# Seven-product pairs in the last block of a second MLP

### Which function is being tuned?

```python
def _moe_ref(x, w_in, w_out):            # w_in 512 x 2048
    h = x @ w_in
    r = np.maximum(h, 0.0)
    g = r * r
    return (g @ w_out).astype(np.float32)

def _moe2_ref(x, w_gate, w_val, w_out):  # w_gate, w_val 512 x 1536
    gate = 1.0 / (1.0 + np.exp(-(x @ w_gate)))
    val = x @ w_val
    return (gate * val @ w_out).astype(np.float32)

def reference(**kwargs):
    attn_out = _attn_ref(...)
    x = attn_out.transpose(0, 2, 1, 3).reshape(B * S, H * D)
    x = _moe_ref(x=x, ...)
    return _moe2_ref(x=x, ...)
```

### What does the change do?

Pairs 0 to 3 of the second MLP's last block take their down projection in seven products. Their hidden values are gated by GpSimd instead of VectorE, and the tile sums are kept in the first half of the buffer of the token differences. The sums of the second down weights are formed by GpSimd and ScalarE during the block before, in the buffers of the raw weights, and stored. The weights of the first two such pairs are fetched at their own first unit, where before they were fetched behind the down projection two pairs ahead. The whole last block now gives its results with features in the partitions, eight of 384 columns for a plain pair instead of six of 512, and the host turns that part of the output. The diff, cut:

```diff
     OPS = 7
-    SEVENS = (0, 6, 4)
-    SUMMED = max(SEVENS)
+    SEVENS = (0, 6, 4, 0, 0, 4)
+    SUMMED = max(SEVENS[:NB])
+    SUMMED2 = SEVENS[-1]
+    TURNED = 2 * NB - 1
     assert 2 * D == P and DF == P and TILES == 9 and KC == 4 and DM == 512 and NB * TB == TOKENS
...
     dn_kept = nc.dram_tensor("dn_kept", [PREP_DN, P, 4 * DM], F32, kind="Internal").ap()
-    sum_kept = nc.dram_tensor("sum_kept", [SUMMED, P, 2, 2, DM], F32, kind="Internal").ap()
+    sum_kept = nc.dram_tensor("sum_kept", [SUMMED + SUMMED2, P, 2, 2, DM], F32, kind="Internal").ap()
...
+        def hidden(q):
+            return hid[:, units_of(q)[-1] % 3]
...
-            return hid[:, (q - 1) % 3]
+            return hid[:, (q - 1) % 3] if q < Q2 else x_diff[:, 0:2].rearrange("p i k c -> p (i k) c")
+        def sums_of(k):
+            if k < SUMMED:
+                return t_sums, t_tops
+            return (a_raw[:, i].rearrange("p (a b) c -> p a (b c)", a=2) for i in range(2))
...
-            h, t = hid[:, q % 3], hidden_sums(q)
+            h, t = hidden(q), hidden_sums(q)
             return (h[:, 0, :], t[:, 1, :], h[:, 3, :], t[:, 0, :], t[:, 2, :], h[:, 1, :], t[:, 3, :])[i]
...
-            return 0 <= q < Q2 and q % PAIRS[0] < SEVENS[q // PAIRS[0]]
+            if not 0 <= q < QS:
+                return False
+            blk, p, pairs = block_of(q)
+            return p < SEVENS[blk]
...
-            return (2 * OPS - YN) * sevens(q) + (YN * q if q <= Q2 else YN * Q2 + ON * (q - Q2))
+            return sum(2 * OPS if seven(n) else results(n) for n in range(q))
+        def results(q):
+            return YN if q < Q2 or block_of(q)[0] == TURNED else ON
+        def turned(q):
+            return results(q) == YN
+        def summed_beside(n):
+            q = pair_of(n) - Q2 - (NB - 2) * PAIRS[1]
+            k = {0: 0, **{j + 1: j for j in range(1, SUMMED2)}}.get(q) if n >= U2 else None
+            return None if k is None else SUMMED + k
...
                 if seven(q - 2) and not seven(q - 1) and j == 0:
-                    pool.wait_ge(c_set, 3 * seven_blocks(q // PAIRS[0] + 1))
+                    pool.wait_ge(c_set, 3 * seven_blocks(block_of(q)[0] + 1))
                 nc.gpsimd.tensor_tensor(g_split[:, q % 2, 1, at, :], hid[:, u % 3, at, :],
...
+            def gate(u, j):
+                q, at = pair_of(u), (slice(1, 3), slice(3, 4))[j]
+                pool.wait_ge(gated_set, 2 * (q - Q2) + j)
+                pool.wait_ge(sig_set, q - Q2 + 1)
+                pool.wait_ge(sum_set, 5 * u + 4 + j)
+                nc.gpsimd.tensor_tensor(hid[:, u % 3, at, :], hid[:, u % 3, at, :], hid[:, (u - 1) % 3, at, :],
+                                        ALU.mult).then_inc(gated_set, 1)
...
-                h, t = hid[:, q % 3], hidden_sums(q)
-                pool.wait_ge(sq_set, 2 * q + 2)
+                h, t = hidden(q), hidden_sums(q)
+                if q < Q2:
+                    pool.wait_ge(sq_set, 2 * q + 2)
+                else:
+                    pool.wait_ge(gated_set, 2 * (q - Q2) + 2)
+                    pool.wait_ge(a_used, q - Q2 + 1)
+                    pool.wait_ge(x_lo, OPS * (block_of(q)[0] + 1))
                 if i == 0 and seven(q - 1):
...
-                pool.wait_ge(y_summed, y_before(PAIRS[0] * blk + SEVENS[blk]))
+                first = PAIRS[0] * blk if blk < NB else Q2 + PAIRS[1] * (blk - NB)
+                pool.wait_ge(y_summed, y_before(first + SEVENS[blk]))
                 for i, th in ((0, 1), (1, 1), (1, 0)):
-                    c = rows_of(blk, i, th)
+                    c = rows_of(blk % NB, i, th)
                     nc.gpsimd.tensor_tensor(c, c, u_sum[:], ALU.add).then_inc(c_set, 1)
...
                             x_rest(blk + 1, i)
-                    if seven(q):
+                    k = summed_beside(n)
+                    if k is not None and n == units_of(q)[0]:
+                        weight_sums(k)
+                    elif k is not None:
+                        weight_sums_rest(k)
+                    if seven(q) and n == units_of(q)[-1]:
+                        if q >= Q2:
+                            gate(n, 0)
+                            gate(n, 1)
                         for i in range(3):
...
                     sp.wait_ge(t_set, 4 * k)
-                sp.dma_start(d_raw[:], w_out[k]).then_inc(dw_landed, 16)
+                if k == SUMMED:
+                    sp.wait_ge(dn_lo, PREP_DN)
+                sp.dma_start(d_raw[:], w_out[k] if k < SUMMED else w_out2[k - SUMMED]).then_inc(dw_landed, 16)
             def keep_sums(k):
+                sums, tops = sums_of(k)
                 sp.wait_ge(t_lo, k + 1)
-                sp.dma_start(sum_kept[k, :, 0], t_tops).then_inc(t_stored, 16)
-                sp.dma_start(sum_kept[k, :, 1], t_sums).then_inc(t_stored, 16)
+                sp.dma_start(sum_kept[k, :, 0], tops).then_inc(t_stored, 16)
+                sp.dma_start(sum_kept[k, :, 1], sums).then_inc(t_stored, 16)
...
                 sp.wait_ge(y_done, y_before(q if seven(q) and q % 2 == 0 and not seven(q - 1) else q - 1))
+                if seven(q) and q >= Q2 and sevens(q) - sevens(Q2) <= 1:
+                    sp.wait_ge(up_lo, 2 * PREP_UP)
+                    sp.wait_ge(dn_lo, PREP_DN)
+                    sp.wait_ge(t_stored, 32 * (SUMMED + SUMMED2))
                 if seven(q) and sevens(q) <= 1:
...
                         load_up(n + 3)
+                    if q >= Q2 and seven(q) and p < 2 and n == units_of(q)[0]:
+                        load_dn(q)
                 elif kind == "down":
+                    k = n - (Q2 + (NB - 2) * PAIRS[1]) + 1
+                    if 1 <= k <= SUMMED2:
+                        keep_sums(SUMMED + k - 1)
+                    if 0 <= k < SUMMED2:
+                        load_for_sums(SUMMED + k)
                     if n + 2 < QS:
                         if prepared_dn(n + 2) is None:
-                            if not (n + 2 < Q2 and prepared_beside(n + 1) is not None):
+                            if n + 2 < Q2 and prepared_beside(n + 1) is None or \
+                                    n + 2 >= Q2 and not (seven(n + 2) and block_of(n + 2)[1] < 2):
                                 load_dn(n + 2)
...
                     if n >= Q2 and p == pairs - 1:
-                        for i in range(ON):
+                        for i in range(results(n)):
                             r = result(n, i)
                             sp.wait_ge(y_summed, y_before(n) + i + 1)
-                            sp.dma_start(out_dram[blk - NB, r], out_tile(blk - NB, r)).then_inc(out_stored, 16)
-            sp.wait_ge(out_stored, 16 * NB * ON)
+                            if turned(n):
+                                sp.dma_start(out_turned[blk - NB, r // KC, r % KC],
+                                             sum_tile(blk - NB, r)).then_inc(out_stored, 16)
+                            else:
+                                sp.dma_start(out_dram[blk - NB, r], out_tile(blk - NB, r)).then_inc(out_stored, 16)
+            sp.wait_ge(out_stored, 16 * ((NB - 1) * ON + YN))
...
                 n = prepared_up(u)
+                if u >= U2 and u % 2 == 1 and seven(q - 2):
+                    pe.wait_ge(y_summed, y_before(q - 1))
                 if n is None:
...
                         step = 2 * i + half
+                        if q >= Q2 and step == 3:
+                            pe.wait_ge(sum_set, 5 * units_of(q + 1)[-1] + 5)
+                        if q >= Q2 and step == 6:
+                            pe.wait_ge(a_used, q + 1 - Q2 + 1)
                         if STEP_THERE[step] is not None:
...
+            def weight_sums_top(k):
+                sums, tops = sums_of(k)
+                act.wait_ge(t_set, 4 * k + 4)
+                act.wait_ge(t_stored, 32 * k)
+                nc.scalar.copy(tops.bitcast(F32R), sums).then_inc(t_hi, 1)
...
                     elif (n - U2) % 2 == 0:
+                        if seven(q - 1):
+                            op_top(q - 1, OPS - 1)
                         sigmoid_first(n)
                         sigmoid_rest(n)
+                        if summed_beside(n) is not None:
+                            weight_sums_top(summed_beside(n))
+                    elif seven(q):
+                        for i in range(OPS - 1):
+                            op_top(q, i)
                     else:
...
                 dve.wait_ge(sum_set, 5 * u + 4 + j)
+                if seven(pair_of(u) - 1):
+                    dve.wait_ge(gated_set, 2 * (pair_of(u) - Q2) + j)
                 nc.vector.tensor_tensor(hid[:, u % 3, at, :], hid[:, u % 3, at, :], hid[:, (u - 1) % 3, at, :],
...
                         combine(n, i)
-                        if i == (3 if p == 1 else 1) and q < Q2 and seven(q - 1):
+                        if i == (3 if p == 1 and q < Q2 else 1) and first and seven(q - 1):
                             last_hidden_sum(q - 1)
...
```

(48 more changed lines are left out.)

### What did one profiled run look like?

How to read it: one execution, slowest core, us unless ns; L and a number is a source line. 1 busy time by engine, 2 the same in 40 slices (tenths; PEclk the granted TensorE clock), 3 DMA queues, 4 the chain that set the end, 5 groups by cost and what they waited for, 6 DMA issues and landing times.

```text
span 982.7 us, 15505 instructions
## 1 busy us (share of the span) xinstructions
PE 975.9 (99%) x5678; PEld 931.3 (95%) x5678; DVE 633.1 (64%) x1017; ACT 427.5 (44%) x723; POOL 651.9 (66%) x658
## 2 busy tenths in 40 slices
PE   8999999999999999999999999999999999999998
PEld 8999999899999999999999999999899999999997
DVE  6888888965445587765784555555565555555555
ACT  6777777885546354453444622332221113111110
POOL 4965555599998796995869998999912332421111
PEclk9999999999999999999999999999999999999999
DMA  7344443717769777557755447786975655765531
GB/s 198 103 145 137 141 140 117 248 65 251 269 226 360 308 273 295 213 194 285 283 204 196 180 161 263 291 307 222 365 283 215 220 209 193 238 255 193 193 118 65
DMA packets 50796, 211.85 MB, mean 216 GB/s; under 512 B 22688, under 2 KB 24736, under 8 KB 36384
## 3 DMA queue, kind: packets, MB, share of 16 engines
q1 hardware_dynamic: 50496, 210.62, 59.6%
q10 hardware_dynamic: 224, 0.23, 0.1%
HBM read 148.44 MB, written 62.39 MB: 215 GB/s over the span
## 4 chain that ended last, share of the span: by engine, by line
PE 97%; DVE 3%; issue 0%; DVEq 0%
PE ab_ps L927 20%; PE y_ps L977 15%; PE d_ps L927 12%; PE y_ps L973 12%; PE b_ps L927 7%; PE num_ps L844 6%; PE proj_ps L744 5%; PE y_ps L948 5%; PE kv_ps L765 5%; PE a_ps L927 5%; PE q_tr_ps L826 2%; PE b_ps L948 2%; PE a_ps L948 1%; PE kv_ps L759 1%; DVE row_max L1271 1%; DVE den L1287 1%
## 5 line engine op out<-in xcount | busy, mean ns | idle before, releaser
L440 POOL TENSOR_TENSOR g_split<-hid,g_split 128x384 fp32r<-128x384 f32 x128 | 126.3, 1023 | 202.1 <-ACT g_split L1196 195.4
L927 PE MATMUL ab_ps<-x_ops,up_w 128*128 128x384 f32 x1140 | 216.4, 335 | 0.4 <-DVE hid L1390 0.4
L927 PEld LDWEIGHTS ab_ps<-x_ops,up_w 128*128 128x128 f32 x1140 | 199.8, 188 | 1.9 <-DVE hid L1390 0.7
L1446 DVE TENSOR_TENSOR x<-y_ps,x 128x384 f32<-128x384 f32 (+1 forms) x194 | 119.7, 619 | 96.7 <-PE y_ps L973 50.2
L977 PE MATMUL y_ps<-dn_w,g_split 128*128 128x512 f32 x648 | 150.0, 390 | 0.0
L977 PEld LDWEIGHTS y_ps<-dn_w,g_split 128*128 128x128 f32 x648 | 121.4, 188 | 24.8
L927 PE MATMUL d_ps<-x_ops,up_w 128*128 128x384 f32 x720 | 144.1, 334 | 0.0
L927 PEld LDWEIGHTS d_ps<-x_ops,up_w 128*128 128x128 f32 x720 | 126.5, 188 | 0.0
L973 PE MATMUL y_ps<-g_split,dn_w 128*128 128x384 f32 x672 | 118.2, 334 | 0.0
L973 PEld LDWEIGHTS y_ps<-g_split,dn_w 128*128 128x128 f32 x672 | 116.6, 188 | 0.0
L1402 DVE TENSOR_TENSOR hid<-ab_ps,hid 128x384 f32<-128x384 f32 x114 | 63.5, 557 | 80.6 <-PE ab_ps L927 80.3
(11 more groups left out here) (105 smaller groups left out, 1677.6 us busy)
## 6 DMA issues: line engine op xcount, KB each, us to landing
up_w<-up_kept SPq DMA_DIRECT2D x40, 1792.0 KB, 7.7
up_kept<-up_w SPq DMA_DIRECT2D x20, 1792.0 KB, 8.8
dn_w<-dn_kept SPq DMA_DIRECT2D x28, 1024.0 KB, 4.8
dn_kept<-dn_w SPq DMA_DIRECT2D x14, 1024.0 KB, 6.6
d_raw<-w_out SPq DMA_DIRECT2D x20, 512.0 KB, 5.1
dn_w<-sum_kept SPq DMA_DIRECT2D x10, 1024.0 KB, 7.0
sum_kept<-x SPq DMA_DIRECT2D x12, 512.0 KB, 3.7
q_in<-q_t SPq DMA_DIRECT2D x8, 576.0 KB, 4.0
```

The source lines that it names most:

```text
L440: nc.gpsimd.tensor_tensor(g_split[:, q % 2, 1, at, :], hid[:, u % 3, at, :], g_split[:, q % 2, 0, at, :].bitcast(F32), ALU.subtract).then_ ...
L927: mm = nc.tensor.matmul(bank[side(u)], up_w[u % 3][:, wp, a, k * P:(k + 1) * P], x_ops[:, i, xp, k, :], start=i < 3 and k == 0 and m == 0, ...
L1446: nc.vector.tensor_tensor(to, of, to, ALU.add).then_inc(y_summed, 1)
```

### How fast was the old version?

| | |
|---|---|
| time, median of 3 runs | 984.09 us (983.89 to 984.33) |
| the profiled execution: time, span | 984.51 us, 982.7 us |
| TensorE matmuls busy | 975.9 us (99%) |
| VectorE, ScalarE, GpSimd busy | 633.1 (64%), 427.5 (44%), 651.9 us (66%) |
| chain that ended last | 97% TensorE, 3% VectorE |
| granted clock | 1.0 |

### What was predicted before the run?

TensorE, busy for 99% of the span, was taken as the bound, so its time and any new stall were summed: -3.6 + 0.3 - 0.3 + 0.8 = -2.8 us, so 981.3 us, range 980.4 to 982.5.

### Did it help?

About level: a run takes 0.23% less time than it did.

| | before | after |
|---|---|---|
| time, median of 11 runs | 984.29 us (983.74 to 985.40) | 981.96 us (981.35 to 983.15) |
| ratio | | 0.9977, 95% interval 0.9968 to 0.9987 |
| span of the profiled execution | 982.7 us | 979.5 us |
| last block, start of its first up projection to end of its last matmul | 136.84 us | 134.72 us |
| last matmul's end to the end of the span | 3.15 us | 2.82 us |

The account below looks back on a forecast made before the run.

Parts of the forecast that it names:

- Four pairs at 0.90 us each: Last block of the second MLP: four pairs' down projections go from 8.18 to 7.28 us, 3.6 us less.
- The two plain pairs in the new layout: Last block's other two down projections go from 8.18 to 8.32 us, 0.3 us more.
- The end behind the last matmul: After the last matmul: the last result is smaller, so what follows may be 0.3 us shorter.
- One stall behind the first pair: After the last block's first pair: VectorE waits for GpSimd's chain, delaying the seventh product; 0.8 us, once.
- behind the later pairs nothing stalls: Later pairs: a 7.3 us down projection covers the chain; GpSimd's about 14 us fits a pair of 22 us.
- GpSimd's operands coming late: Strongest way to slower: late gates, sums and remainders at four pairs stall TensorE some 5 us, ending at 986 us.
- The weight sums in the block before: Block before the last: the weight sums fall on a GpSimd that has room; no term in the sum.

### Why was the prediction right, and what it missed?

The main cause of the gain is that four down projections of the last block take 42 matmuls of 384 columns instead of 36 of 512: three of the four went from 8.20 to 7.28 us. TensorE was busy for 99% of the span, so its time is the kernel's time. With the new layout kept and the seven-product form taken out, nothing of the gain was left: 984.40 us against 984.49 for the kernel before.

The forecast was 2.8 us less than the 984.09 us on record, 981.3 us (range 980.4 to 982.5). Measured were 981.96 us, 2.3 us less than 984.29. The kernel before came out 0.2 us higher in this comparison, so the forecast gain was 0.5 us too large, and the 0.83 that the prediction gave to a gain of over 0.2% was won narrowly: 0.23%, with an interval that reaches down to 0.13%. Term by term:

- Four pairs at 0.90 us each, -3.6 us: right. Three gained 0.92 us; the fourth gained 0.43, for a reason of its own (below).
- The two plain pairs in the new layout, +0.3 us: right, 16.66 us for the two instead of 16.38.
- The end behind the last matmul, -0.3 us: right, 2.82 instead of 3.15 us.
- One stall behind the first pair, where GpSimd's chain of gates and tile sums reaches into the next up projection and VectorE's own fourth sum, which waits for it, holds up the third of the five combinations by which VectorE empties the banks of the products, and with it the seventh product of the unit, +0.8 us: right in place and in mechanism, and right in size by luck. The two units of that up projection, gate and value, took 15.45 instead of 14.56 us, and putting VectorE's fourth sum two combinations later took all 0.89 us out of the last block. But the parts that the prediction lists (2.1 + 1.05 + 2 x 1.05 for GpSimd, 0.6 for VectorE) make 5.85 us; with the third combination of 0.56 us behind them, that ends 6.4 us after the unit's start, 0.4 later than before, and the slack of 0.3 leaves a stall of 0.1 us, not 0.8 (0.3 if the chain is counted from the end of the last product in front, 0.16 us behind the unit's start). In the trace GpSimd's part took 5.26 us (856.44 to 861.70), as listed. What was wrong is VectorE's sum, put at 0.6 us: it took 1.36, having begun beside a GpSimd operation, and 0.56 where it was put ahead of one. By an estimate from these numbers, with 0.6 us the seventh product would have started 6.26 us after its unit instead of 7.02, against 6.24 before: no stall. A shorter chain in front takes the stall away too: with the gates back on VectorE its sum again took 1.36 us, but GpSimd's tile sums began 0.9 us earlier, and the seventh product started 6.24 us after its unit.
- The statement that behind the later pairs nothing stalls: wrong once, and this is the main part of what the gain fell short by. The prediction looked for GpSimd's operands coming late, and they did not: GpSimd was busy for 12.7 of the 21.84 us of each of the second and the third pair, where about 14 of 22 were forecast. The one pause came from VectorE. In the up projection in front of the fourth seven-product down projection, VectorE still did the gates, and they stood ahead of its first result sum, which reads the bank that the fifth of the projection's 14 steps needs: 7.77 us instead of 7.28, so 0.49 us. With the gates of all seven-product pairs back on VectorE, all four down projections paused, 7.80 to 7.84 us each. With that fifth pair gated by GpSimd too, and the fourth sum later, no pause was left and the last block took 1.38 us less (133.34 for 134.72), the sum of the two stalls.
- The weight sums in the block before, no cost: right. TensorE was busy for all of the 137 us from 706 to 843, before and after.

So the 2.3 us are 3.7 us of matmuls saved, less 0.3 for the layout of the two plain pairs, less 1.4 of two stalls, plus 0.3 at the end. The last block and the end behind it, read off the traces, give 2.45 us; the 0.1 us more is spread over the four up projections that follow a new down projection, each 0.02 to 0.03 us shorter than before.

### What carries over to other kernels?

When work moves off an engine so that a tighter pipeline fits, list every place where the old order is still used beside the new form, above all the first item after the last changed one: its old duties stand in front of the new form's results. Here the form hands over a result each 0.52 us, and its fifth step writes into the first bank again. A first sum that started 1.8 us after the first matmul made TensorE pause for 0.4 us, and one that started after 0.72 us did not; the latest start without a pause is about 1.4 us by estimate (1.8 less 0.4), which no run tried. And a sum that waits for another engine's chain belongs behind the combinations that TensorE waits for, not between them: moving it was worth 0.89 us here. Size such a chain by what its operations take while the other engine works, 1.36 us here, and not by what they take alone, 0.56.

### What did the runs show of the hardware that was not expected?

A VectorE operation with two inputs from SBUF stretches while GpSimd works in SBUF, and GpSimd's stretches in turn; VectorE's operations of 384 columns with one input from PSUM took 0.54 to 0.56 us whether GpSimd was busy or not. The fourth tile sum of the first pair took 1.36 us when it began 0.08 us after a GpSimd subtraction, and 0.56 us when it came ahead of one, which then took 1.33 instead of 1.02 us. The Trainium skill, "SBUF — State Buffer", section "SBUF: two separate sides", describes this as an exclusive lock on a port pair that the two engines share, held for a whole instruction by whichever starts first, also for VectorE operations with two SBUF inputs; these traces agree, at 1.36 against 0.56 us. The gate of 768 columns, VectorE's first of a pair, took 0.96 us at each pair of the second MLP's second block, where GpSimd was busy for half of the time, and 1.04 to 1.85 us in the first, where it was busy for 97%.

How long the loser waits was not the same from one execution to the next. At the end of the second MLP's first block VectorE gates 768 columns while GpSimd has four subtractions in a row. VectorE and GpSimd in the timeline of the changed kernel:

```profile
687.67 2.01 POOL L534 TENSOR_TENSOR x_diff<-x 128x384 f32<-128x384 f32 x2
...
688.75 1.74 DVE L1559 TENSOR_TENSOR hid<-hid 128x768 f32<-128x768 f32 x1
689.61 3.06 POOL L534 TENSOR_TENSOR x_diff<-x,x_diff 128x384 f32<-128x384 f32 x2
```

And of the kernel with the fourth sum later, which is the same up to there:

```profile
687.57 1.99 POOL L534 TENSOR_TENSOR x_diff<-x 128x384 f32<-128x384 f32 x2
...
688.60 3.73 DVE L1559 TENSOR_TENSOR hid<-hid 128x768 f32<-128x768 f32 x1
...
689.52 1.99 POOL L534 TENSOR_TENSOR x_diff<-x,x_diff 128x384 f32<-128x384 f32 x2
...
694.20 2.98 PE L1065 MATMUL y_ps<-dn_w,g_split 128*128 128x512 f32 x12 [1.14 <-DVE x L1550]
```

In the first, by these times, VectorE got in after the second subtraction, and the two that followed took 3.06 us instead of 1.99. In the other it waited until all four were over, 3.73 us in all, the results stayed in their banks, and TensorE stood still for 1.14 us. What decides which of the two happens was not tried. Of the six traces here only this one has the long wait; in the other five the same gate took 1.62 to 1.74 us. It is why the last block of that execution begins at 843.21 us although the kernel is the faster one. That it is one source of the spread of up to 2 us between executions of one program is likely, and not shown.
